# A mixture-of-experts kernel whose block is opened without GpSimd's drain at its end

### What is the reference?

```python
def _moe2_ref(x, w_gate, w1, w2, capacity):
    ...
    h = np.maximum(np.einsum('ecd,edf->ecf', disp, w1), 0.0)
    y = np.einsum('ecf,efd->ecd', h, w2)
    out = np.zeros((N, D), dtype=np.float32)
    for i in range(N):
        if keep[i]:
            out[i] = gate_w[i] * y[expert_idx[i], pos[i]]
    return out.astype(np.float32)
```

### What was edited?

`nc.Block` is given `no_gpsimd_drain=True`. Every instruction and wait that the source names itself stays, SyncE's wait for all scatters of the second layer too.

```diff
@@ -337,7 +337,7 @@
             step(total - 2, nearly=True)
             step(total - 1, tail=True)
 
-        block = ctx.enter_context(nc.Block())
+        block = ctx.enter_context(nc.Block(no_gpsimd_drain=True))
 
         @block.sync
         def _(sp):
```

### Where does the old version spend its time?

One profiled execution on the slowest core, in us unless ns is written; L12 is line 12 of the kernel. 1 busy time (PEld: TensorE's weight loads), 2 busy tenths in 40 slices (PEclk: granted clock), 3 DMA queues, 4 the chain that ended last, 5 costly groups with the idle time before them and its releaser, 6 DMA issues.

```text
span 680.8 us, 14880 instructions
## 1 busy us (share of the span) xinstructions
PE 605.3 (89%) x4126; PEld 492.3 (72%) x4127; DVE 439.8 (65%) x1014; ACT 185.1 (27%) x241; POOL 404.3 (59%) x274
## 2 busy tenths in 40 slices
PE   3888874799999999999999469999999999999593
PEld 3676653688888888888888347888888888888482
DVE  3877857559879999978999564544543454543331
ACT  2687742022231222224314300022024200233220
POOL 1136413393798449798986811663576771669961
PEclk9999995899999999999999659999999999999797
DMA  9899970488466235566564511432434541246610
GB/s 209 221 288 295 245 227 31 157 310 276 155 223 231 77 134 181 168 217 213 208 220 153 159 33 32 155 123 85 168 127 154 190 146 63 104 155 214 229 47 39
DMA packets 81997, 113.33 MB, mean 166 GB/s; under 512 B 30553, under 2 KB 48985, under 8 KB 81840
## 3 DMA queue, kind: packets, MB, share of 16 engines
q1 hardware_dynamic: 67616, 86.00, 40.3%
q0 software_dynamic: 7840, 24.64, 10.4%
q10 hardware_dynamic: 6512, 2.30, 1.3%
HBM read 94.05 MB, written 20.08 MB: 168 GB/s over the span
## 4 chain that ended last, share of the span: by engine, by line
PE 75%; DVE 8%; issue 5%; DMA 4%; ACT 3%; POOL 2%; POOLq 1%; ACTq 1%; DVEq 0%; SPq 0%
PE b L1151 20%; PE b L1153 20%; PE b L1152 20%; PE b L1173 5%; PE b L1146 2%; PE b L1075 2%; PE b L1053 2%; POOL wl L460 2%; DMA out<-y,sidx 1%; DMA ring<-in_moe_w 1%; PE b L1063 1%; DVE kT L731 1%; DVE xrow L742 1%; DMA cap_i<-in_capacity 1%; ACT wh L662 1%
## 5 line engine op out<-in xcount | busy, mean ns | idle before, releaser
L460 POOL TENSOR_TENSOR wl<-ring,wh (+1 forms) x128 | 302.7, 2395 | 31.1 <-ACT wh L662 26.4
L662 ACT CAST wh<-ring 128x1024 f32 (+1 forms) x112 | 113.2, 1048 | 394.7 <-PE b L1153 301.2
L1151 PE MATMUL b<-wh,xTh 128*128 x320 | 131.5, 411 | 5.6 <-DVE xTl L894 3.8
L1151 PE MATMUL b<-wh,hTh 128*128 x320 | 130.7, 409 | 1.2 <-DVE hTl L909 1.2
L1153 PE MATMUL b<-wl,xTh 128*128 x320 | 127.8, 399 | 0.0
L1152 PE MATMUL b<-wh,xTl 128*128 x320 | 127.7, 399 | 0.0
L1153 PE MATMUL b<-wl,hTh 128*128 x320 | 127.2, 398 | 0.0
L1152 PE MATMUL b<-wh,hTl 128*128 x320 | 127.1, 397 | 0.0
L963 DVE SCALAR_TENSOR_TENSOR unread<-b,gates,wg_rows 128x512 f32<-128x512 f32 x144 | 99.3, 746 | 0.0
L879 DVE TENSOR_SCALAR h<-b 128x512 f32<-128x512 f32 x80 | 55.5, 697 | 55.7 <-PE b L1153 54.4
L918 DVE TENSOR_SCALAR sidx<-b 128x1 int32 (+1 forms) x38 | 6.2, 162 | 115.2 <-PE b L1153 60.0
(11 more groups left out here) (170 smaller groups left out, 646.8 us busy)
## 6 DMA issues: line engine op xcount, KB each, us to landing
ring<-in_moe_w SPq DMA_DIRECT2D x128, 512.0 KB, 3.3
vin<-in_v SPq DMA_DIRECT2D x72, 64.0 KB, 4.2
x<-xrow POOLq DMA_DIRECT2D x18, 256.0 KB, 5.5
out<-zeros SPq DMA_DIRECT2D x18, 256.0 KB
qin<-in_q SPq DMA_DIRECT2D x6, 512.0 KB, 6.7
kin<-in_k SPq DMA_DIRECT2D x6, 512.0 KB, 6.3
wg_rows<-in_moe_w_gate ACTq DMA_DIRECT2D x1, 2048.0 KB, 7.4
qin<-in_q SPq DMA_DIRECT2D x2, 384.0 KB, 5.6
```

Of the source, the lines that this page charges most:

```text
L460: nc.gpsimd.tensor_tensor(low, src, high.bitcast(F32), ALU.subtract).then_inc(wl_here, 1)
L662: nc.scalar.copy(dst, ring[:, i % RING]).then_inc(wh_here, 1)
L1151: nc.tensor.matmul(dst, high, weights(wh, *wt), start=start, stop=False)
```

### How long did it take before?

| | before |
|---|---|
| time, median of 3 runs | 685.4 us |
| span of the profiled execution | 680.8 us |
| granted TensorE clock, mean | 0.946 |
| PE busy | 605.3 us (89%) |
| DVE busy | 439.8 us (65%) |
| POOL (GpSimd) busy | 404.3 us (59%) |
| ACT busy | 185.1 us (27%) |
| chain that ended last | PE 75%, DVE 8%, issue 5%, DMA 4% |

### What was predicted before the run?

The prediction took TensorE to bound the kernel up to its last scatter, then GpSimd's drain to hold the end. Launch overhead of 4.6 us unchanged, 685.4 - 6.2 = 679.2 us, range 678.0 to 684.6 us.

### What happened to the run time?

The edit saved 1.0% of the run time.

| | before | after |
|---|---|---|
| time, median of the first comparison | 685.47 us (4 runs, 684.64 to 686.78) | 678.09 us (4 runs, 675.71 to 679.0) |
| ratio, 95% interval | | 0.9898 (0.9869 to 0.9927) |
| time, median of a later comparison on one chip | 684.8 us (11 runs, 682.05 to 687.02) | 677.3 us (6 runs, 676.06 to 678.24) |
| ratio, 95% interval | | 0.9894 (0.9872 to 0.9915) |
| span of the profiled execution | 680.8 us | 675.8 us |

The account below looks back on a forecast made before the run.

Parts of the forecast that it names:

- Nothing but GpSimd's drain holds the end: End of the block: with output in memory at 674.3 us, only GpSimd's drain holds the end until 680.6 us, 6.3 us.
- The predicted 6.2 us: End of the span: the gain from leaving out GpSimd's drain, taken off the 685.4 us launch time.
- where 0.1 was put: After SyncE's wait at 674.3 us: closing semaphores take about 0.1 us, for a span near 674.5 us.
- The landing was said to come 2.7 us after the scatter's issue: Last scatter, issued by GpSimd at 670.7 us: such scatters land about 2.7 us after their issue.
- The drain isn't waiting for the scatter: GpSimd's closing drain: it lasts 6.3 us past the scatter's landing, so it isn't waiting for it.
- The drain is a fixed cost of settling GpSimd: GpSimd's closing drain, 9.29 us long: its 6.3 us past the landing are a fixed cost of settling GpSimd.
- The launch has 4.6 us on top of the span: Outside the span: launch time exceeds it by 4.6 us (685.4 less 680.8), assumed to stay.
- The strongest way to the other side: Behind the span: the drain's 6.3 us only move there, time stays 685.4 us; chance of within 0.2% 0.21.
- the milder form in which a cheaper settling follows: Launch's end: GpSimd must settle but more cheaply, so the time ends in between; no chance of its own given.
- The size: Whole launch: 679.2 us, 0.9% less than 685.4 us; chance of faster by over 0.2% 0.76.

### Why was the prediction right on the time, and where its reasons were off?

The main cause: GpSimd's drain at the end of the block lasted 8.1 us beyond GpSimd's last instruction, and 6.3 us beyond SyncE's arrival at its own closing instruction (674.3 us), when the output had landed. Without it the stretch from the last scatter to the end of the span (the tail) fell from 9.3 to 3.1 us, and the time from 684.8 to 677.3 us in the larger of two comparisons. When 6.4 us of plain memsets were put where the drain had been, the time was that of before again (684.24 against 683.88 us, ratio 1.0011, interval 0.9988 to 1.0034).

- *Nothing but GpSimd's drain holds the end, from 674.3 to 680.6 us; without it the end goes by SyncE's wait.* Right. After the change SyncE's wait ends last, and the span closes 0.3 us behind it. The predicted 6.2 us is the tail's measured difference, though the prediction's own figures don't quite give it: 674.3 plus 0.1 us is 674.4 and not 674.5, and from there to 680.8 us it is 6.4 us. The closing took 0.3 us where 0.1 was put. The landing was said to come 2.7 us after the scatter's issue; the 2.7 us count from the start of the scatter's own instruction (671.48 us, which gives 674.2), not from 670.7 us, and the sum didn't use them.
- *The drain isn't waiting for the scatter.* Right. With GpSimd made to wait for all landings first, the drain began at 674.1 us and still took 8.08 us, and the kernel became slower (686.57 against 683.88 us).
- *The drain is a fixed cost of settling GpSimd.* Wrong. It is a cost by the number of DMAs that GpSimd issued. In a small kernel without the computation, whose GpSimd did some memsets and issued scatters of zeros, the drain ended under 0.1 us after GpSimd's last instruction with no scatter, about 0.15 us after it with one, 4.1 us with 49 and 8.1 us with 98, the large kernel's number; each was executed once. Coming later didn't make it shorter: with 98 and 18.7 us of memsets in between it took 8.1 us as well. The prediction's sum didn't need the nature of the cost, since all of it went. Whether the unit is the DMA or its packets stays open: every case had 80 packets to a DMA (7840 for 98, 3920 for 49).
- *The launch has 4.6 us on top of the span.* Wrong: it is 1.7 us in every execution of both kernels that has its span on record. The 4.6 us came from the span of one profiled execution (680.8 us) set against the median of others (685.4 us), and single executions of the kernel before have spans from 679.1 to 685.3 us. The step did no harm because the term was taken as unchanged.
- *The strongest way to the other side: what follows the kernel pays for the settling, and the time stays at 685.4 us.* It didn't happen, nor did the milder form in which a cheaper settling follows: time less span of the same execution is 1.67 to 1.78 us in the kernel before and 1.66 to 1.76 us in the changed one.
- *The size.* Forecast was 679.2 us from a gain of 6.2 us. The first comparison's 678.09 us lies just inside the lower end of the range (678.0 us), and the second's 677.3 us (684.8 us before) lies under it, so that the time came out inside the range is partly luck. Measured were gains of 7.4 us in the first comparison and 7.5 us in the second, whose intervals (5.0 to 9.0 us and 5.8 to 8.8 us) hold 6.2 us. Whether the other 1.2 us are more than the scatter of executions isn't settled. The traces show no shortening of the body (the last scatter began at 671.48 us before, and at 672.73 and 671.87 us in two executions after), and the kernel with memsets in the drain's place leaves at most 1.1 us for it.

The page "VectorE: DVE Perf Modes" of the Trainium skill (section "The DRAIN you can't avoid") says that the drains which the runtime puts around a kernel take about 12 ns, constant, on all five engines. The drains here are others, those of the block's end, and that figure can't be carried over to them. SyncE's took 12 and 13 ns, but GpSimd's took 9287 ns before the change, VectorE's 764, TensorE's 3077 and ScalarE's 3417 ns. A drain's row here includes the engine's work still running under it: ScalarE's last instruction ended at 655.03 us and its drain at 655.1 us. On GpSimd the cost by software DMAs comes on top.

The page "Perfetto Trace Analysis" of the Trainium skill (section "DMA Instruction — SWDGE (GPSIMD)") says that a software DMA's instruction ends when its descriptors are made, not when the data has moved. The traces agree: the last scatter's instruction took 0.97 us, and the last scatters landed 2.6 to 2.8 us after their instructions began.

### What carries over to other kernels?

At the end of a program, compare the closing rows of all engines: what the last of them takes beyond the wait for the output is on the path in full, even where its engine counts as idle. Where GpSimd issues DMAs, and each is waited for by its semaphore on some engine before the end, its drain buys nothing for the output and costs about 0.083 us for each DMA issued (at 80 packets to a DMA). The cost counts from GpSimd's last instruction, so a part runs under the wait for the last landing: of 8.1 us, 6.2 were won. With two or three DMAs there is little to win, with 98 it was 1% of this kernel. A drain 20 us later, with everything landed, cost the same. What else the drain may secure, for a program that follows for instance, no run here shows. Don't set the span of one execution against the median of others: take time and span of the same execution.

### What was not expected of the hardware?

GpSimd's drain costs by the number of software DMAs issued in the program: under 0.1 us beyond the last instruction with none, about 0.15 us with one, 4.1 us with 49, 8.1 us with 98. It keeps that price for 20 us after the last one's instruction, 18.7 us of it with all of them landed. In the large kernel too a drain of GpSimd's costs little while it has issued no DMA: the one at the start of the program, before any DMA of its own, took 169 ns with memsets under it. What GpSimd does in the drain no run here shows.

The granted clock that a profile averages over the span also covers a tail in which TensorE has no work. The view by stretches of the kernel before has, after the stretch and its length in us, in the columns PE, PEld, DVE, ACT and POOL busy, granted clock, DMA share and GB/s:

```profile
674.00:680.00 6.00, 0.00 (x0) 0.00 (x0) 0.00 (x0) 0.00 (x0) 0.00 (x0) 0.50 0.00 0
660.00:674.00 14.00, 9.47 (x45) 7.42 (x43) 4.37 (x8) 0.00 (x0) 4.98 (x4) 0.93 0.12 47
```

At 0.50, the 1.2 GHz level, the drain's 6 us drew the mean down without costing a matmul anything. In the second comparison the median of the mean clocks was 0.944 before and 0.950 after, and part of that is only this tail: by an estimate from these numbers, taking 6.2 us at 0.50 out of 683.1 us at 0.944 gives 0.948.
